# Four chunks of the first product worked out in two column ranges, 192 and 96, into the same bank

**Profiler page.** How to read it: one execution, slowest core, us unless ns; L and a number is a source line. 1 busy time by engine, 2 the same in 40 slices (tenths; PEclk the granted TensorE clock), 3 DMA queues, 4 the chain that set the end, 5 groups by cost and what they waited for, 6 DMA issues and landing times.

```text
span 906.7 us, 15100 instructions
## 1 busy us (share of the span) xinstructions
PE 895.6 (99%) x5875; PEld 837.6 (92%) x5875; DVE 608.1 (67%) x1058; ACT 440.2 (49%) x1073; POOL 331.7 (37%) x160
## 2 busy tenths in 40 slices
PE   9999899999999999999999999999999999999998
PEld 7888899999999999999999998999989999899897
DVE  4677767766765776645145977767767777677675
ACT  5557455644546445453466634434444434434433
POOL 8679978688585976856100000000000000000000
PEclk9999999999999999999999999999999999999999
DMA  9654142221414221100155400200200200200000
GB/s 313 220 192 146 44 163 85 73 83 67 151 71 137 84 71 42 45 27 1 57 153 168 117 1 1 70 1 1 70 1 0 71 1 1 70 1 1 36 1 35
DMA packets 22038, 65.15 MB, mean 72 GB/s; under 512 B 2272, under 2 KB 9440, under 8 KB 21968
## 3 DMA queue, kind: packets, MB, share of 16 engines
q1 hardware_dynamic: 21968, 64.20, 21.2%
HBM read 54.76 MB, written 9.44 MB: 71 GB/s over the span
## 4 chain that ended last, share of the span: by engine, by line
PE 94%; POOL 3%; DVE 1%; issue 1%; ACT 0%; DMA 0%; ACTq 0%; POOLq 0%; DVEq 0%
PE bank L1437 22%; PE bank L1451 22%; PE bank L665 21%; PE bank L714 21%; PE bank L290 2%; POOL prod L466 2%; PE bank L560 1%; POOL w_lo L743 1%; PE bank L608 1%; PE bank L487 1%; PE bank L633 1%; PE bank L299 0%; PE bank L377 0%; DMA qk_first<-in_qk_grp 0%; DVE w_lo L743 0%
## 5 line engine op out<-in xcount | busy, mean ns | idle before, releaser
L665 PE MATMUL bank<-x_hi,w_hi 128*128 128x288 f32 x508 | 155.1, 305 | 3.7 <-DVE g_lo L703 3.7
L466 POOL TENSOR_TENSOR prod<-sc,vt 128x1344 f32<-128x1344 f32 x42 | 134.8, 3236 | 59.1 <-DVE sc L454 50.5
L714 PE MATMUL bank<-g_hi,w_hi 128*128 128x288 f32 x512 | 151.5, 296 | 0.0
L714 PE MATMUL bank<-g_hi,w_lo 128*128 128x288 f32 x512 | 151.0, 295 | 0.0
L714 PE MATMUL bank<-g_lo,w_hi 128*128 128x288 f32 x512 | 150.9, 295 | 0.0
L703 DVE TENSOR_TENSOR g_lo<-bank,g_hi 128x288 fp32r<-128x288 f32 x128 | 58.1, 455 | 138.3 <-ACT g_hi L698 138.2
L665 PE MATMUL bank<-x_lo,w_hi 128*128 128x288 f32 x508 | 150.6, 297 | 0.0
L665 PE MATMUL bank<-x_hi,w_lo 128*128 128x288 f32 x508 | 150.5, 296 | 0.0
L1111 ACT ACTIVATE sp_abs<-bank 128x384 f32<-128x384 f32 x96 | 46.9, 489 | 194.4 <-PE bank L1437 194.3
L420 POOL TENSOR_TENSOR prod<-qt,kt 128x1344 f32<-128x1344 f32 x42 | 130.5, 3115 | 24.1 <-DVE sc L427 20.5
L1437 PE MATMUL bank<-x_lo,w_hi 128*128 128x384 f32 x384 | 129.9, 338 | 0.0
(11 more groups left out here) (110 smaller groups left out, 1632.9 us busy)
## 6 DMA issues: line engine op xcount, KB each, us to landing
w_raw<-in_w SPq DMA_DIRECT2D x32, 512.0 KB, 4.0
qk<-in_qk_grp SPq DMA_DIRECT2D x12, 576.0 KB, 4.8
kt<-in_k_loc SPq DMA_DIRECT2D x7, 960.0 KB, 4.8
vt<-in_v_loc SPq DMA_DIRECT2D x7, 960.0 KB, 4.8
vg<-in_v_grp SPq DMA_DIRECT2D x16, 320.0 KB, 3.5
x_scratch<-ys SPq DMA_DIRECT2D x32, 144.0 KB, 3.2
x_raw<-x_scratch SPq DMA_DIRECT2D x6, 768.0 KB, 4.6
out<-y SPq DMA_DIRECT2D x18, 256.0 KB, 2.0
```

The lines of the kernel that those rows point to most:

```text
L466: nc.gpsimd.tensor_tensor(dst, pb, win, ALU.mult).then_inc(prod_ready[m % 2], 1)
L665: last = nc.tensor.matmul(h_ps[f % 2][:, 0:NT], w[:, f, wc], x[:, T % 2, kc], start=(kc == 0 and i == 0), stop=(kc == KC - 1 and i == 2))
L714: last = nc.tensor.matmul(y_ps[d][:, 0:NT], w[:, f, wc], g[:, f % 2], start=(f == 0 and i == 0), stop=(f == FC - 1 and i == 2))
```

**Starting point.**

| what | value |
|---|---|
| time, median of 3 runs | 905.18 us (905.02 to 906.31) |
| span of the profiled execution | 906.7 us |
| TensorE matmul (PE) busy | 895.6 us, 99%, 5875 records |
| TensorE weight load (PEld) busy | 837.6 us, 92% |
| VectorE (DVE) busy | 608.1 us, 67% |
| ScalarE (ACT) busy | 440.2 us, 49% |
| GpSimd (POOL) busy | 331.7 us, 37% |
| chain that ended last | PE 94%, POOL 3%, DVE 1% |
| L665 (`hidden_in`) on that chain | 21% |
| granted TensorE clock, 95 to 100 us, 100 to 105, 105 to 110 | 1.00, 0.81, 0.85 |

**Reference program.**

```python
# attention of 4 batches, 8 heads, 576 positions, 64 per head: two parts, added
q_d, k_d, v_d = means of 4 positions each            # 144 groups
out_up    = repeat(softmax(q_d @ k_d.T / 8) @ v_d, 4)
out_local = softmax(q @ k.T / 8 where |i - j| < 4) @ v
x = (out_up + out_local)                             # as 2304 tokens x 512
# layer 1 (d_ff 2048)
h = np.maximum(x @ w_in, 0.0)
x = h * h @ w_out
# layer 2 (d_ff 2048)
h = x @ w_in2
g = np.maximum(h, 0.0) + np.log1p(np.exp(-np.abs(h)))
out = g @ w_out2
```

**Patch.** For tile 0 and chunks 12 to 15 `hidden_in` makes the whole chain of 12 matmuls for columns 0 to 191 first, and then for columns 192 to 287, into the same bank. Each range starts and ends its own accumulation, and one signal is given at the end of both. In `hidden_act` the two waits change places, for all chunks.

```diff
+PARTED = (12, 13, 14, 15)
+PARTS = ((0, 192), (192, NT))
...
-            for kc in range(KC):
-                if f == 0:
-                    pe.wait_ge(x_ready, KC * (T - 1) + kc + 1)
-                wc = slice(kc * P, kc * P + P)
-                for i, (w, x) in enumerate(((w_hi, x_hi), (w_hi, x_lo), (w_lo, x_hi))):
-                    last = nc.tensor.matmul(h_ps[f % 2][:, 0:NT], w[:, f, wc], x[:, T % 2, kc],
-                                            start=(kc == 0 and i == 0), stop=(kc == KC - 1 and i == 2))
+            parts = PARTS if T == 0 and f in PARTED else ((0, NT),)
+            for lo, hi in parts:
+                for kc in range(KC):
+                    if f == 0:
+                        pe.wait_ge(x_ready, KC * (T - 1) + kc + 1)
+                    wc = slice(kc * P, kc * P + P)
+                    for i, (w, x) in enumerate(((w_hi, x_hi), (w_hi, x_lo), (w_lo, x_hi))):
+                        last = nc.tensor.matmul(h_ps[f % 2][:, lo:hi], w[:, f, wc], x[:, T % 2, kc, lo:hi],
+                                                start=(kc == 0 and i == 0), stop=(kc == KC - 1 and i == 2))
             last.then_inc(h_ready, 1)
...
             h = h_ps[f % 2][:, 0:NT]
-            a.wait_ge(h_ready, n + 1)
             if n:
                 a.wait_ge(gh_ready, n)
+            a.wait_ge(h_ready, n + 1)
```

**Estimate beforehand.** TensorE was taken to bound the kernel where the change acts. Added weight load of 2.1 us at the end, minus 1.2 us for the vanished slow stretch, gave +0.9 us: 906.1 us, range 904.2 to 920.5.

**Effect.** The kernel needs nearly the same time, 0.29% more.

| what | before | after |
|---|---|---|
| time, median of 19 runs each | 905.11 us (903.13 to 909.46) | 908.20 us (906.08 to 914.65) |
| ratio, with 95% interval | | 1.0029 (1.0018 to 1.0039) |
| span of the profiled execution | 906.7 us | 907.4 us |
| PE busy, records | 895.6 us, 5875 | 898.0 us, 5923 |
| PEld busy | 837.6 us | 840.2 us |

The kernel became slower by 0.29% by the ratio, which is 2.6 us of 905.11 (1.6 to 3.5 us by the interval); the two medians lie 3.1 us apart. A span, the time from the first to the last instruction, is 1.8 us shorter than the device time of the same execution (903.1 us and 904.89 us with no chunk parted). So the profiled execution of before took some 908.5 us, 3.4 us above the median of its kernel; that of after took 909.15 us, 1.0 us above its own. The two traces differ by 0.7 us only.

A forecast was written before the change was run, and what follows sets the result against it.

The forecast's parts named there:

- the main term: Chunks 14 and 15, behind the wait for the attention's sum: their added weight load goes to the end, +2.1 us.
- The price of a pair: Narrow matmuls of 192 and 96 columns: 0.11 us of weight load each, 0.22 us for 0.133, 1.05 us a chunk.
- The first two chunks, 12 and 13, fill a wait and cost nothing: Before the attention's sum: their 2.1 us go into a 2.38 us wait independent of them, leaving 0.3 us idle.
- The slow stretch of about 1.2 us should go: TensorE behind the wait for the attention's sum: 0.25 us spacing instead of 0.13 should vanish once filled, -1.2 us.
- The strongest other way: Narrow matmuls run like plain float32: 0.52 us a pair, +18.6 us, 3.6 absorbed, about 920 us; no separate chance given.
- The swapped waits: On ScalarE: changing their order should cost nothing, as both must be met either way.

**Why the prediction came out in its range, and which term missed.**

The forecast was 906.1 us, 0.9 us more than before, as 2.1 us of added weight load minus 1.2 us from a clock that no longer falls. Measured were 908.20 us and 2.6 us more by the ratio (1.6 to 3.5). The direction and the main term were right; the second term was not there in the usual execution. The stated range, 904.2 to 920.5 us, holds the result mainly because it was made wide for another course of events, and a change within 0.2% had been thought a little more likely (0.50) than a clear slowdown (0.44).

**The cause.** Each of these float32r matmuls loads 128 columns of weights, and the load takes 0.11 us. It hides under 288 streamed columns (0.13 us), and not under 192 or 96. A pair costs 0.22 us where one matmul took 0.13, and a parted chunk 1.09 us more in the chain of waits. Parting all 16 chunks of tile 3, far from any wait, cost 18.2 us (ratio 1.0201), 1.1 us a chunk; with 64 weight columns in each load the distance between starts fell from 0.11 us to 0.09 for 192 columns and 0.06 for 96. Chunks 14 and 15 lie behind the wait for the attention's sum, on the path to the end, which is 2.2 us; two traces that take the same course, with these two chunks parted and with none, have spans 2.1 us apart (905.2 and 903.1 us). The 2.2 us lie inside the measured 1.6 to 3.5. What makes up the rest, 0.4 us by the ratio and 0.9 us by the medians (905.11 and 908.20 us), is not shown.

**The price of a pair, foretold as 0.22 us: right.** It was read from the first 288-column matmul behind the attention's short ones, which is followed 0.11 us later than the others (0.24 us and 0.13). The trace after the change shows 0.11 us between starts, for 192 and 96 columns alike.

**The first two chunks, 12 and 13, fill a wait and cost nothing: right in the traces and in the total of the timed runs, not shown for every execution.** The wait for the attention's sum fell from 2.38 to 0.45 us (0.3 had been foretold) and ended at the same place. With chunks 12 and 13 alone parted the kernel took 905.82 us, ratio 1.0002 (0.9991 to 1.0013). The full change, which adds chunks 14 and 15 to that, took 908.20 us: 2.4 us for the two that nothing absorbs. The timed runs of the two kernels fall into the same three groups, whose means lie 2.3, 2.3 and 2.6 us apart: 904.0 to 904.5, 905.4 to 906.0 and 906.6 to 906.8 us with two chunks parted, and 906.1 to 906.8, 907.8 to 908.4 and 909.1 to 909.4 us with four, plus one run of 914.65. But where only 1.2 us of that wait are left, as in the trace of the next paragraph, 2.2 us cannot all go into it, and an estimated 1.0 us stays. No such execution was traced with chunks 12 and 13 parted; if it is common, it explains why the medians lie 3.1 us apart and not 2.2.

**"The slow stretch of about 1.2 us should go": this term failed.** The forecast took 1.2 us off because TensorE's clock would no longer fall behind the filled wait. In the traces of before and after the slow stretch did go: in 100 to 105 us the granted clock was 0.81 before and 1.00 after, and the two traces differ by 0.7 us, about the 0.9 foretold. But the traced execution of before was not the usual one. With its 1.8 us outside the span it took some 908.5 us, and 21 of 29 runs of that kernel took 904.4 to 905.9 us. The kernel with only ScalarE's two waits swapped has runs in the same place, and its trace, of 904.89 us, shows what such an execution does: the clock falls already behind the first wait, for `g_lo` (0.77 in 85 to 90 us), the second wait, for the attention's sum, has 1.2 us left, and no slow stretch follows it (1.00). There was nothing to win back there, and parting chunks 12 and 13 alone won nothing in the median. It seems to have won in the slower executions, since none of its 12 runs took more than 906.8 us, and 7 of 29 runs of the kernel before took 907.0 to 908.5 us. The warning stood in the numbers beforehand: a span of 906.7 us, without the part outside it, above a median time of 905.18 us.

**What the clock's gain is worth where it does occur.** Parting chunks 14 and 15 alone cost 6.0 us in the median (911.16 us), more than all four together. In an execution of it that took 913.47 us the second wait stayed at 2.40 us, the clock was at half behind it (0.75 in 100 to 105 us, 0.50 in 105 to 110), and the 24 narrow matmuls of chunk 14 took 4.99 us in place of 2.69. The load is slower by the clock too, 0.21 us for 0.11. So parting chunks 12 and 13 seems to keep chunks 14 and 15 from meeting a halved clock in most runs: only one of 19 runs of the full change is above 910 us, and 7 of 12 with chunks 14 and 15 alone parted. The traces show the filled wait and the full clock behind it; that the wait's length decides is argued from them.

**The strongest other way, narrow matmuls at the pace of plain float32, 920 us: did not occur.** It wanted 0.52 us for a pair; the trace shows 0.22.

**The swapped waits, taken as free: not refuted.** Alone they gave a ratio of 1.0011 (0.9996 to 1.0026), and relu takes 411 ns in the median, 410 before. The kernel with chunks 12 and 13 parted has the swap too, and its ratio is 1.0002. Whether the swap holds some tenths of a microsecond of the 2.6 stays open. Open as well is why an execution takes one course or the other.

**What to carry to other kernels.**

Splitting a matmul by its moving columns repeats its weight load; it is free on a busy engine only while each part streams longer than the load takes, here 0.11 us for 128 columns of float32r weights against 0.46 ns for each streamed column. Extra work on the busiest engine costs nothing if it lies before a wait that does not depend on it and is long enough, and full price behind that wait: ask of each piece on which side it lies, and of the wait how long it is in the usual run. Before a term is taken from a stretch that may differ from run to run (a slow clock), compare the profiled execution's own time with the median: if it is slower, the stretch may be why, and the gain may not exist in the usual run.

**What the runs showed that was not expected.**

The half clock behind a wait lasted very differently from one execution to another: about 3 us in the traced one of before (103.5 to 106.4 us), 6 us with tile 3 parted (103.1 to 109.1 us), and 9 us in the second trace with chunks 14 and 15 alone parted (103.2 to 112.5 us), each behind a wait of 2.4 us. Behind a second wait of 0.5 or 1.2 us it was not seen; behind the first wait, of 1.8 to 1.9 us, it was there in two of eight traces, where the prediction had taken from one trace that this wait leaves the clock alone.

Which of the two courses an execution takes goes with its first microseconds. The first chain rows of the traced execution of before, and of that with only the waits swapped:

```profile
6.59 1.42 PE bank L290 x6
8.01 1.18 PE bank L560 x8
```

```profile
6.35 0.77 PE bank L293 x6
7.13 0.65 PE bank L563 x8
```

The same matmuls run at about half pace for longer in the first, and the second wait ends 2.3 us later there (103.47 and 101.20 us). The granted clock of the profile is 1.00 in 5 to 10 us in both, so this half pace is read from the durations alone. All five traces with the late start show the second wait ending after 103 us, all three with the early start before 101.3 us. The Trainium skill, page "TensorE: Matmul & The Clock Gate", section "What's actually happening", says that the engine's clock is halved by default and that activity releases it; the pace at the start agrees with it: the first twelve plain float32 matmuls of `keep_busy` take 2.77 us in every trace, and twelve later ones 1.50 us in the trace of before (at 42.23 us). The granted clock, shown as 1.00 there, does not bear it out.
